# First tile of an attention and feed-forward kernel: casts of the output weights on another engine, masks and key maxima at other places in the step

## What was changed

In the first tile the high parts of 15 of the 16 w_out chunks are cast on ScalarE, two behind each odd step's sine, and no longer on GpSimd. The masks of pairs 11 to 16, of which only that of pair 11 stood in an odd step, stand in odd steps behind the third operation of the argument reduction. The key maxima of batch 1 come in steps 3, 5, 7 and 9 in place of 3, 4, 5 and 6. On TensorE the transposes of pair 8 move behind the first product of step 1, and its values behind the scores of pair 10 and the value means of batch 1; its copy out of PSUM on ScalarE moves behind the sine of step 0.

```diff
@@ -257,7 +257,7 @@
         x_hi_done = sem("x_hi_done")
         x_lo_done = sem("x_lo_done")
         win_hi_done = sem("win_hi_done")
-        wout_hi_done = sem("wout_hi_done")
+        wout_hi_early = sem("wout_hi_early")
         win_hi_early = sem("win_hi_early")
         wout_hi_act = sem("wout_hi_act")
         win_split = sem("win_split")
@@ -474,12 +474,12 @@
 
             def split_out(m, half=None):
                 c = m % C
-                if m < C:
+                if m == 0:
                     pool.wait_ge(wout_in[c], 16)
-                    nc.gpsimd.tensor_scalar(wout_hi[c][:], wout_raw[c][:], 1.0, 0.0, ALU.mult, ALU.add).then_inc(wout_hi_done, 1)
-                    pool.wait_ge(wout_hi_done, m + 1)
+                    nc.gpsimd.tensor_scalar(wout_hi[c][:], wout_raw[c][:], 1.0, 0.0, ALU.mult, ALU.add).then_inc(wout_hi_early, 1)
+                    pool.wait_ge(wout_hi_early, 1)
                 else:
-                    pool.wait_ge(wout_hi_act, m + 1 - C)
+                    pool.wait_ge(wout_hi_act, m)
                 part = slice(None) if half is None else slice(half * DM // 2, (half + 1) * DM // 2)
                 last = nc.gpsimd.tensor_tensor(wout_lo[c][:, part], wout_raw[c][:, part], wout_hi[c][:, part].bitcast(F32),
                                                ALU.subtract)
@@ -767,24 +767,23 @@
             scores(FIRST + 1)
             weigh_values(7)
             first_product(0, 2, 4)
+            first_product(1)
             transpose_probs(FIRST)
-            first_product(1)
+            scores(FIRST + 2)
+            for c in range(VC):
+                sum_values(1, c)
+            weigh_values(FIRST)
 
             def ahead_of_first(n):
                 j = FIRST + n // 2
                 if 2 < n < MIX and n % 2 == 0 and j + 1 < PAIRS:
                     scores(j + 1)
-                if n < MIX and n % 2 == 1:
+                if 1 < n < MIX and n % 2 == 1:
                     weigh_values(j)
 
             def behind_first(n):
                 if 0 < n < MIX and n % 2 == 0:
                     transpose_probs(FIRST + n // 2)
-                if n == 1:
-                    scores(FIRST + 2)
-                    for c in range(VC):
-                        sum_values(1, c)
-
 
             for n in range(STEPS + LAG1):
                 behind = n - LAG1
@@ -893,7 +892,6 @@
             x_hi_part(6)
             x_hi_part(7)
             exponentials(FIRST + 1)
-            copy_probs_t(FIRST)
 
             act.wait_ge(bias_set, 2)
             for n in range(STEPS):
@@ -907,19 +905,24 @@
                 if n >= 1:
                     g_hi_part(n - 1)
                 if n == 1:
+                    copy_vsum(1)
                     x_hi_part(j)
                 if 0 < n < MIX and n % 2 == 0 and j + 1 == PAIRS:
                     copy_probs_t(j)
-                if n == 1:
-                    copy_vsum(1)
                 if n < MIX and n % 2 == 0 and j + 1 < PAIRS:
                     nc.scalar.preload_act_table(ACT.Sin)
                 if tile_ends(n, LAG1):
                     copy_finished(n - LAG1)
                 act.wait_ge(r_ready, n + 1)
                 nc.scalar.activation(arg[n % 3][:], arg[n % 3][:], ACT.Sin, bias=bias_halfpi[:]).then_inc(cos_ready, 1)
+                if n == 0:
+                    copy_probs_t(FIRST)
                 if EARLY_CHUNKS <= n + AHEAD < C:
                     win_hi_part(n + AHEAD)
+                if n < C and n % 2 == 1:
+                    wout_hi_part(n)
+                    if n + 1 < C:
+                        wout_hi_part(n + 1)
                 if MIX < n < STEPS - 1:
                     win_hi_part(C + n - MIX - 1)
                 if MIX + LAG1 < n < STEPS - 1:
@@ -1022,10 +1025,10 @@
                                                     op0=ALU.mult, op1=ALU.add))
                 if n == 1:
                     x_lo_part(FIRST)
-                if n == 3:
-                    mask_scores(FIRST + 3)
                 link(nc.vector.scalar_tensor_tensor(out=r[:], in0=turns[:], scalar=-PI2_LO, in1=r[:],
                                                     op0=ALU.mult, op1=ALU.add))
+                if 1 < n < C and n % 2 == 1:
+                    mask_scores(FIRST + (n + 1) // 2 + 1)
                 nc.vector.tensor_scalar(r[:], r[:], QUARTER, QUARTER - TURN, ALU.min, ALU.max).then_inc(r_ready, 1)
 
             nc.vector.memset(warm[:], 0.5).then_inc(warm_set, 1)
@@ -1056,7 +1059,7 @@
 
             for n in range(STEPS):
                 j = FIRST + n // 2
-                if 4 < n < MIX and n % 2 == 0 and j + 1 < PAIRS:
+                if C < n < MIX and n % 2 == 0 and j + 1 < PAIRS:
                     mask_scores(j + 1)
                 if n >= 1 and not tile_ends(n - 1, LAG1):
                     g_cos(n - 1)
@@ -1069,8 +1072,8 @@
                 reduce_argument(n)
                 if n == 0:
                     normalise(FIRST + 1)
-                if 3 <= n < 3 + NP:
-                    sum_keys(1, n - 3)
+                if n % 2 == 1 and 3 <= n < 3 + 2 * NP:
+                    sum_keys(1, (n - 3) // 2)
                 if tile_ends(n, LAG1):
                     t = (n - LAG1) // C
                     x2_lo_part(t, range(2))
```

## What the kernel has to compute

```python
# attention: 2 batches, 8 heads, 768 positions, 64 columns a head
k_sum = k.reshape(B, H, nb, 32, D).max(axis=3)        # key maxima
v_sum = v.reshape(B, H, nb, 32, D).mean(axis=3)
scores_l = where(|i - j| < 16, scale * q @ k.T, -1e9)  # local window
scores_s = scale * q @ k_sum.T + log(32)
a = softmax(concatenate([scores_l, scores_s]))
x = a @ concatenate([v, v_sum])                        # 1536 x 512
h = x @ w_in1;  x = (h * cos(h)) @ w_out1              # w_in 512 x 2048, w_out 2048 x 512
h = x @ w_in2;  y = (h * tanh(softplus(h))) @ w_out2
```

## The kernel as it stood

| | before |
|---|---|
| median of three runs | 607.31 us (606.89 to 609.04) |
| profiled execution, its own time | 608.88 us |
| span in the trace | 606.9 us |
| PE busy | 594.7 us (98%) |
| DVE busy | 466.9 us (77%) |
| ACT busy | 318.5 us (52%) |
| POOL busy | 259.8 us (43%) |
| chain that ended last | PE 92%, DVE 4%, ACT 2%, issue 1% |

### One profiled run, no edit

One profiled execution on the slowest core, in us unless ns is written; L12 is line 12 of the kernel. 1 busy time (PEld: TensorE's weight loads), 2 busy tenths in 40 slices (PEclk: granted clock), 3 DMA queues, 4 the chain that ended last, 5 costly groups with the idle time before them and its releaser, 6 DMA issues.

```text
span 606.9 us, 9025 instructions
## 1 busy us (share of the span) xinstructions
PE 594.7 (98%) x3322; PEld 474.0 (78%) x3322; DVE 466.9 (77%) x843; ACT 318.5 (52%) x628; POOL 259.8 (43%) x236
## 2 busy tenths in 40 slices
PE   8899899999999999999999999999999999999997
PEld 6677677777777778888888778888888888888885
DVE  5878877777676566778888799999976776776675
ACT  5846666656466652443434655454644444644452
POOL 5756777774222222347677434553322122222210
PEclk9999999999999999999999999999999999999999
DMA  8999231111111000123323100000100000100001
GB/s 305 313 359 270 74 107 39 54 40 39 48 51 39 19 16 0 44 78 105 105 74 118 36 0 1 0 2 1 70 1 0 1 1 1 69 1 1 1 0 70
DMA packets 29035, 38.72 MB, mean 64 GB/s; under 512 B 10816, under 2 KB 15424, under 8 KB 28992
## 3 DMA queue, kind: packets, MB, share of 16 engines
q1 hardware_dynamic: 28992, 38.15, 20.0%
HBM read 34.21 MB, written 3.15 MB: 62 GB/s over the span
## 4 chain that ended last, share of the span: by engine, by line
PE 92%; DVE 4%; ACT 2%; issue 1%; POOL 0%; POOLq 0%; DVEq 0%
PE ps L706 43%; PE ps L666 15%; PE ps L668 14%; PE ps L667 14%; PE ps L643 2%; PE ps L607 2%; PE ps L625 1%; PE ps L732 1%; DVE probs L986 1%; DVE probs L997 1%; DVE arg L1027 0%; ACT L902 0%; DVE x_lo L1002 0%; PE ps L683 0%; DVE ksum L971 0%
## 5 line engine op out<-in xcount | busy, mean ns | idle before, releaser
L666 PE MATMUL ps<-x_hi,win_hi 128*128 128x512 f32 x384 | 154.1, 401 | 0.0
L668 PE MATMUL ps<-x_hi,win_lo 128*128 128x512 f32 x384 | 150.7, 392 | 0.0
L667 PE MATMUL ps<-x_lo,win_hi 128*128 128x512 f32 x384 | 150.1, 391 | 0.0
L496 POOL TENSOR_TENSOR g_lo<-g_raw,g_hi 128x512 fp32r<-128x512 f32 x45 | 64.4, 1430 | 171.9 <-ACT g_hi L861 171.9
L492 POOL TENSOR_TENSOR g_lo<-arg,g_hi 128x512 fp32r<-128x512 f32 x48 | 72.4, 1508 | 95.3 <-ACT g_hi L858 95.3
L920 ACT ACTIVATE arg<-arg,bias_halfpi 128x512 f32<-128x512 f32 x48 | 34.8, 724 | 115.2 <-DVE arg L1029 115.0
L666 PEld LDWEIGHTS ps<-x_hi,win_hi 128*128 128x128 f32 x384 | 72.0, 188 | 18.7 <-issue 2.3
L668 PEld LDWEIGHTS ps<-x_hi,win_lo 128*128 128x128 f32 x384 | 72.1, 188 | 16.4
L667 PEld LDWEIGHTS ps<-x_lo,win_hi 128*128 128x128 f32 x384 | 72.1, 188 | 15.1
L706 PE MATMUL ps<-g_hi,wout_hi 128*128 128x512 f32 x192 | 77.6, 404 | 0.0
L706 PE MATMUL ps<-g_hi,wout_lo 128*128 128x512 f32 x192 | 76.2, 397 | 0.0
(11 more groups left out here) (93 smaller groups left out, 987.1 us busy)
## 6 DMA issues: line engine op xcount, KB each, us to landing
win_raw<-w_in_dram SPq DMA_DIRECT2D x32, 256.0 KB, 2.8
wout_raw<-w_out_dram SPq DMA_DIRECT2D x32, 256.0 KB, 3.0
k_t<-k_dram SPq DMA_DIRECT2D x8, 400.0 KB, 8.5
v_rows<-v_dram SPq DMA_DIRECT2D x4, 768.0 KB, 8.5
keys_ring<-kw_dram SPq DMA_DIRECT2D x16, 192.0 KB, 2.8
v_ring<-vw_dram SPq DMA_DIRECT2D x16, 192.0 KB
out_dram<-result SPq DMA_DIRECT2D x12, 256.0 KB, 2.2
q_ring<-q_dram SPq DMA_DIRECT2D x16, 128.0 KB, 2.6
```

The lines of the kernel that those rows point to most:

```text
L496: nc.gpsimd.tensor_tensor(g2_lo[n % 3][:], g_raw[n % 2][:], g2_hi[n % 3][:].bitcast(F32), ALU.subtract).then_inc(g_lo_done, 1)
L666: nc.tensor.matmul(dst, win_hi[c][:, k, :], x_hi[t][k][:], start=(k == 0), stop=False)
L667: nc.tensor.matmul(dst, win_hi[c][:, k, :], x_lo[t][k][:], start=False, stop=False)
L668: last = nc.tensor.matmul(dst, win_lo[c][:, k, :], x_hi[t][k][:], start=False, stop=(k == KD - 1))
```

## Expected

The prediction took TensorE to bound this stretch, only just, at 13.08 us per two steps. Its sum was 607.3 - 3.6 - 1 + 9 - 1.5 = about 610 us, predicted as 610.0 us, range 603.5 to 614.5.

## On the chip

Run time went up by 1.2%.

The changed kernel takes 615.25 us (median of five runs, 614.31 to 615.77); the kernel before took 607.75 us in runs beside it (606.89 to 609.04). The ratio is 1.0116, with a 95% interval of 1.0103 to 1.0129: 7.5 us slower. The forecast was slower too, but by 2.7 us.

The account below looks back on a forecast made before the run.

Parts of the forecast that it names:

- the path from odd sine to odd sine: Odd sine through ScalarE and VectorE to next odd sine: additions of 2.05 us exceed its slack by 1.35 us per two steps.
- the casts cost because of their place: Behind each odd sine, inside the circle: two w_out casts add 1.2 us, at 0.60 us each.
- That idle time: ScalarE's idle 4.91 us before its odd sine: doesn't take up the additions, as VectorE then works through its part.
- some 0.85 us a round: Ahead of the end of the odd argument: four masks of 0.27 us, partly overlapped, add some 0.85 us.
- 0.7 us of slack: In the circle between odd sines: about 0.7 us spare in two steps, as VectorE waited 0.70 us for TensorE.
- buffers hide 1.5 us: First tile: buffers between the engines hide some 1.5 us of the added time, once.
- The gain of 3.6 us: Transposes at 74.28: removing TensorE's 2.08 us wait and 1.56 us of slower matmuls behind it saves 3.6 us together.
- The 1 us for the new opening: At the opening: moving the transposes and values of pair 8 may bring some 1 us.
- GpSimd's relief: A little less GpSimd work may shorten VectorE's operations; no size given.
- 9 us for what is added to the rounds: Six or seven rounds of the first tile: the excess of 1.35 us each makes 8 to 9.5 us, summed as 9.

Follow-up runs that it names:

- both edits: The changed kernel with the two w_out casts ahead of each odd sine and the masks of pairs 12 to 16 back in the even steps: 604.68 us.

## Afterwards

### Why the kernel became slower, and by more than forecast

The main cause is that the change puts two w_out casts on ScalarE behind each odd sine and four masks on VectorE ahead of the end of each odd argument. Both places lie on the closed path from one odd sine through ScalarE's even step, x_hi, x_lo, the normalisation and the argument to the next odd sine. That path, a round of two steps, set the pace of the first tile: it grew from 13.47 us in its quiet rounds to 14.90, six rounds took 89.40 us for 82.16, and the kernel 615.25 us for 607.75. With the casts ahead of the sine and the masks back in the even steps, and all else of the change kept, the round was 13.05 us and the kernel took 604.68 us.

1. That the path from odd sine to odd sine would set the pace of the changed kernel was right. In its chain of waits a round holds no TensorE at all, and the time from the sine of step 13 to the end is 480.3 to 481.4 us in the traced executions of all six kernels measured.

2. That the casts cost because of their place was right. Two of them take 1.04 us of the round (from 105.88 to 106.92 in the chain). Moved to the other side of the same sine, where ScalarE waited 5.29 us for VectorE, the same casts on the same engine left a kernel of 607.93 us. That idle time was no room for work behind the sine, as the prediction said; it was room for work ahead of it.

3. That the masks cost some 0.85 us a round was right for the place that the change gives them: 0.81 us in the trace, and 14.90 against 14.08 us a round with the masks back in the even steps (609.99 us). One place earlier, ahead of the third operation of the argument, four masks cost nothing in step 3 of that kernel: the operation behind them took 0.77 us and not 1.59.

4. The prediction took TensorE, at 13.08 us for two steps, for what bounds the kernel before, and gave the path 0.7 us of slack a round, read from the 0.70 us that VectorE waited for TensorE at 82.83. That was wrong, and it is the first step that failed. The wait stood in the round behind TensorE's long stall: TensorE was late there, so VectorE waited for it. In the later rounds, which end at 113.98 and 127.45, the path took 13.48 and 13.47 us, longer than TensorE's 13.08, and had no slack at all. TensorE ran through these rounds without a wait because the stall had made it late. Nor did buffers hide 1.5 us of what was added: all six rounds of the changed kernel take 14.90 us, from the first on.

5. The gain of 3.6 us from TensorE's wait ahead of the transposes (2.08 us, and 1.56 us of matmuls at the lower clock) was the second step that failed, and the larger one: it took a wait of TensorE for time of the kernel. Where the path sets the pace, TensorE has to wait somewhere, and a wait taken away in one place comes back in another: the changed kernel has 10.7 us of them in fourteen pieces. What the old stall cost the path is what came back to it, in VectorE's 0.70 us at 82.83 and in 0.75 us of ScalarE's copy waiting for the transposes at 89.59. The two rounds that hold these waits took 13.76 and 14.19 us, 1.0 us more than two of 13.47. No run took the stall away alone. The 1.56 us, moreover, seem hardly part of the median from which they were subtracted. The traced execution of the kernel before took 608.88 us, and its granted clock is 0.997 over the whole; of 16 further executions twelve have 0.999 or 1.0 and took 606.88 to 608.14 us, and four have 0.997 and took 608.12 to 609.11.

6. The 1 us for the new opening is not settled. The sine of step 1 starts at 45.29 and 45.84 us in the two traces with the old opening, and at 44.10 to 45.05 us in the four with the new one; one trace each, and their spread is as large as the gain.

7. GpSimd's relief, which the prediction named without a size, is 0.43 us a round: the last two operations of the odd argument take 2.44 us in the 13.47 us rounds before, and 2.00 to 2.03 us in nearly all rounds of the five kernels whose casts have left GpSimd (1.20 us where masks stand ahead of the third operation; 2.16 and 3.00 us in the last round of two kernels). With the casts alone moved to ScalarE the round grew by 0.61 us, 1.04 less 0.43, and the kernel took 610.63 us.

The sum in the right form is that of the path alone: 13.47 + 1.04 + 0.81 - 0.43 = 14.89 us a round, times six, less the 82.16 us that the six rounds took before, is 7.2 us. The forecast had 9 us for what is added to the rounds. Against six rounds of 13.47 us it was 8.5, so that term was near, but in part by luck: the 0.7 us of slack that did not exist stood in for the 0.43 us of GpSimd's relief and for 0.2 us too much for casts and masks. What put the forecast off is the 6.1 us of credit, 3.6 for the stall, 1 for the opening and 1.5 for buffers. Of these the six rounds gave back 1.3 us, by which the 82.16 us before exceed six times 13.47.

### What to carry to other kernels

When two engines hand work to each other in a closed path, add up that path from one instruction to its next instance in the trace, over several rounds, and compare it with the busiest engine's own round: slack read from a single wait can be the echo of a stall. On such a path the order decided here and not the load: work that nobody waits for soon goes ahead of the instruction before which the engine idles, and not behind it. And a stall of the busiest engine is worth only what it adds to the path that paces it.

### What the runs showed of the hardware

The operation of the odd argument that reads two tiles from SBUF takes 0.81 us where GpSimd is mostly at its key copy (in an even step of the kernel with both edits), and 1.59 us beside GpSimd's subtractions; before the change it took 1.04 us, beside a subtraction too, so its length also depends on how the two meet. The next operation, which has one input, took 1.40 us beside a subtraction of GpSimd before the change, 1.40 us again in the sixth round with both edits, and 0.43 us without one. VectorE's operations here are longer beside GpSimd's subtractions, and with only the casts taken from GpSimd the two together became 0.43 us shorter a round, although the casts themselves are no operation of VectorE. The Trainium skill, in "SBUF — State Buffer", section "Who interferes with whom", says that VectorE and GpSimd share a pair of ports, and that a VectorE instruction with two SBUF inputs contends with a GpSimd instruction that reads SBUF. The durations here agree, 1.59 against 0.81 us; for which instruction held the ports no row speaks.

The clock behind TensorE's waits differed too. Busy time by stretch of the kernel before (PE, PEld, DVE, ACT, POOL, then granted clock, DMA share, GB/s), behind its wait of 2.08 us:

```profile
72.00:74.00 2.00, 0.20 (x1) 0.00 (x0) 2.00 (x9) 1.44 (x3) 0.38 (x2) 1.00 0.01 4
...
76.00:78.00 2.00, 2.00 (x6) 1.52 (x6) 1.93 (x3) 1.98 (x9) 1.99 (x3) 0.50 0.00 0
```

and of the kernel with the casts alone moved, behind a wait of 1.65 us:

```profile
74.00:76.00 2.00, 0.35 (x4) 0.29 (x4) 2.00 (x10) 1.99 (x4) 0.69 (x1) 1.00 0.00 0
76.00:78.00 2.00, 2.00 (x12) 1.71 (x11) 1.93 (x4) 1.97 (x3) 2.00 (x3) 1.00 0.03 8
```

After the first the granted clock fell to 0.50, the lower level of 1.2 GHz (0.78, 0.50 and 0.87 in the three stretches of 2 us from 74 to 80 us); after the second it stayed at 1.00, 2.4 GHz, as it did with both edits behind a wait of 1.61 us. Each is one trace, and twelve of 16 further executions of the kernel before have a granted clock of 0.999 or 1.0 over the whole, where this one has 0.997; so the wait of 2.08 us is not shown to bring the fall every time. In the changed kernel, whose waits are 1.5 us at the longest and come every round, the clock shows 1.00 throughout the first tile.
